# Attention: transposes of the probabilities ahead of the fold and the hash on TensorE

### Which function is being tuned?

```python
q_bits = (np.einsum('bhsd,dk->bhsk', q, proj) > 0).astype(np.int64)
k_bits = (np.einsum('bhsd,dk->bhsk', k, proj) > 0).astype(np.int64)
q_bucket = np.sum(q_bits * powers, axis=-1)
k_bucket = np.sum(k_bits * powers, axis=-1)
mask = q_bucket[:, :, :, None] == k_bucket[:, :, None, :]
scores = np.where(mask, scale * np.matmul(q, k.transpose(0, 1, 3, 2)), -1000000000.0)
attn = np.exp(scores - np.max(scores, axis=-1, keepdims=True))
attn = attn / (np.sum(attn, axis=-1, keepdims=True) + 1e-09)
return np.matmul(attn, v).astype(np.float32)
...
x = attn_out.transpose(0, 2, 1, 3).reshape(B * S, H * D)
x = _moe_ref(x=x, **moe_kwargs)
return _moe2_ref(x=x, **moe2_kwargs)
```

### What does the change do?

In TensorE's program each slot's transposes now stand ahead of the fold and of the hash; they stood behind them. In slots with neither, the order is as before. In the last two bodies some single matmuls (counts, ranks) keep their places ahead of both. No other engine's program changes.

```diff
@@ body() of TensorE @@
                         end.then_inc(source0_done, 1)
+                    if not (last and u == 2 * TPB - 1):
+                        transpose_probs(s, u)
                     if u % TPGR == 1 and not (first and u < 7):
...
                         fold_out(j * 4 + (u - 7) // TPGR, (u - 7) // TPGR % 4, j * 2 + (u - 7) // TPB)
                     if u % TPB == 2 and not last:
                         hash_qk(i + 2, 1 - par)
-                    if not (last and u == 2 * TPB - 1):
-                        transpose_probs(s, u)
```

### What did one profiled run look like?

The page is one execution under the profiler, slowest core; times in us unless marked ns, Lnnn a source line. Parts: engine busy times, 40 slices in busy tenths (PEclk is TensorE's granted clock), DMA queues, the critical chain, the costliest instruction groups (busy, mean ns, idle before and its releaser), DMA issues.

```text
span 715.6 us, 13064 instructions
## 1 busy us (share of the span) xinstructions
PE 702.9 (98%) x4028; PEld 600.8 (84%) x4028; DVE 557.6 (78%) x897; ACT 488.9 (68%) x920; POOL 326.7 (46%) x300
## 2 busy tenths in 40 slices
PE   7999999999999999999999999999999999999996
PEld 4999999999999788888888888888888888888884
DVE  8999999999997687179972353798888788888884
ACT  7888887888887748289963453766666665676663
POOL 7887797798642510000000000364555655466453
PEclk9999999999999999999999999999999999999998
DMA  4215512132063478079970000232322533234221
GB/s 137 73 43 177 165 41 61 38 107 97 25 238 108 137 269 275 0 241 349 349 296 0 0 0 27 76 103 88 117 89 88 167 97 88 92 121 140 88 81 66
DMA packets 40530, 85.05 MB, mean 119 GB/s; under 512 B 5584, under 2 KB 9840, under 8 KB 40496
## 3 DMA queue, kind: packets, MB, share of 16 engines
q1 hardware_dynamic: 37776, 77.01, 32.4%
q0 software_dynamic: 2000, 6.98, 3.0%
q10 hardware_dynamic: 720, 0.64, 0.3%
HBM read 76.82 MB, written 6.68 MB: 117 GB/s over the span
## 4 chain that ended last, share of the span: by engine, by line
PE 95%; DVE 2%; POOL 1%; issue 1%; DMA 1%; ACT 0%
PE psA L1735 18%; PE psA L1628 12%; PE psA L1435 10%; PE ps L1465 9%; PE psA L1441 8%; PE psA L1763 6%; PE psA L1760 6%; PE psA L1759 6%; PE ps L1649 4%; PE ps L1650 4%; PE ps L1655 4%; PE ps L1476 3%; PE psA L1563 1%; PE ps L1573 1%; PE ps L1409 1%; PE ps L1441 1%
## 5 line engine op out<-in xcount | busy, mean ns | idle before, releaser
L611 POOL TENSOR_TENSOR hres<-hexp,hres 128x512 f32<-128x512 f32 x46 | 59.9, 1302 | 297.4 <-DVE hres L1361 200.6
L683 ACT ACTIVATE pTh<-psA 128x384 fp32r<-128x384 f32 x192 | 83.8, 490 | 33.3 <-PE psA L1441 32.1
L978 DVE TENSOR_TENSOR pTl<-psA,pTh 128x384 fp32r<-128x384 f32 x192 | 97.9, 551 | 10.4 <-ACT pTh L683 8.9
L971 DVE TENSOR_SCALAR_CACHE_REDUCE psA<-psA 128x768 f32<-128x768 f32 x96 | 91.8, 956 | 1.3 <-PE psA L1435 1.2
L1435 PE MATMUL psA<-K,Q 128*128 128x384 f32 x384 | 89.7, 355 | 2.2 <-ACT probs L667 1.6
L667 ACT ACTIVATE probs<-psA,negmax 128x768 f32<-128x768 f32 x96 | 87.3, 909 | 0.1
L889 ACT ACTIVATE habs<-psA 128x512 f32<-128x512 f32 x48 | 28.7, 598 | 82.0 <-PE psA L1735 82.0
L1257 DVE TENSOR_TENSOR wil<-rawi,wih 128x512 fp32r<-128x512 f32 x48 | 78.2, 1632 | 0.0
L1241 DVE SCALAR_TENSOR_TENSOR hTl<-psA,hTh 128x512 fp32r<-128x512 f32 x32 | 21.9, 686 | 65.9 <-ACT hTh L788 65.9
L614 POOL TENSOR_TENSOR hsum<-hsum,hres 128x512 f32<-128x512 f32 x46 | 69.5, 1511 | 8.2 <-POOL hres L611 8.2
L1759 PE MATMUL psA<-woh,sh 128*128 128x512 f32 x180 | 70.0, 389 | 0.0
(11 more groups left out here) (260 smaller groups left out, 1688.0 us busy)
## 6 DMA issues: line engine op xcount, KB each, us to landing
w2s<-in_moe_w SPq DMA_DIRECT2D x9, 2048.0 KB, 10.2
w1s<-in_moe_w SPq DMA_DIRECT2D x9, 2048.0 KB, 9.1
rawi<-in_moe_w_in SPq DMA_DIRECT2D x48, 256.0 KB, 2.7
rawo<-in_moe_w_out SPq DMA_DIRECT2D x48, 256.0 KB, 2.8
raw<-in_qk SPq DMA_DIRECT2D x16, 384.0 KB, 3.1
vs<-in_v SPq DMA_DIRECT2D x16, 192.0 KB, 2.4
x_rows<-X SPq DMA_DIRECT2D x1, 1728.0 KB, 6.5
x_rows<-X SPq DMA_DIRECT2D x1, 1512.0 KB, 5.7
```

The source lines that it names most:

```text
L683: nc.scalar.activation(pTh[u // TPGR % 2][:, g * TPH:(g + 1) * TPH, u % TPGR * P:(u % TPGR + 1) * P], turn_ps(s)[:, g, 0:HALF].rearrange(" ...
L971: V.tensor_scalar(psA[u % 2][:, :, 0:HALF], psA[u % 2][:, :, 0:HALF], PENALTY, PENALTY, ALU.min, ALU.min, accum_out=negmax[:, u % 4:u % 4 ...
L978: V.tensor_tensor(pTl[u // TPGR % 2][:, g * TPH:(g + 1) * TPH, cols], turn_ps(s)[:, g, 0:HALF].rearrange("p (t n) -> p t n", t=TPH), pTh[u ...
```

### What were the times without the change?

| what | value |
|---|---|
| median of three runs | 717.47 us (717.38 to 718.15) |
| the profiled execution | 717.51 us, span 715.6 us |
| TensorE matmuls, busy | 702.9 us, 98% of the span |
| VectorE busy | 557.6 us, 78% |
| ScalarE busy | 488.9 us, 68% |
| share of TensorE in the chain that ended last | 95% |
| granted clock, mean | 0.997 |
| VectorE's subtraction (L978), idle before | 10.4 us, of it 8.9 for ScalarE |
| ScalarE's high half (L683), idle before | 33.3 us, of it 32.1 for TensorE |

### What was predicted before the run?

The prediction took TensorE to bound the attention, busy 13.61 of 13.61 us per head. Under 1 us gained in gaps against 1.6 us lost in stalls made about 0.8 us net loss: 718.3 us, within 716.0 to 721.5.

### What happened to the run time?

The edit cost 0.8% of the run time.

| kernel | median | runs | ratio to before, 95% interval |
|---|---|---|---|
| before | 717.49 us | 717.38 to 718.15 | |
| after | 723.20 us | 723.10 to 723.33 | 1.008, 1.0068 to 1.0092 |

What follows compares the result with a forecast made beforehand.

Steps and rivals of the forecast that it cites:

- the term for the new stall: Fold slots: TensorE's earlier transposes wait on VectorE's low half, 0.05 us in each of 32 slots, 1.6 us lost.
- almost no slack left: One fold slot: VectorE's subtraction ends at 128.61; transposes starting at 128.44 reach their second half at 128.7.
- That wait goes, so the subtraction slips by about 0.1 us: Fold slots: inverse product starts 0.3 us later, VectorE's 0.23 us wait for ScalarE goes, subtraction slips about 0.1 us.
- The gaps: TensorE between matmuls: transposes start cheaper behind values, scores pay instead; at most 0.05 us in 16 hash slots, under 1 gained.
- The strongest way to slower: Fold slots: TensorE waits for VectorE, VectorE for the later fold, 0.13 us, 32 times, 721.5 us; chance of slower 0.38.

### Why was the prediction wrong?

The attention runs in 96 slots. In each, TensorE makes scores, a part of the values and six transposes; in every third slot also a fold (three small float32 matmuls), in one of six a hash. The second three transposes overwrite what VectorE reads when it subtracts the low half of the slot before, and so wait for it.

- **The direction of the sum was right, its size was not.** It forecast 718.3 us, 0.8 us slower and no change that counts; the kernel took 723.2 us, 5.7 us slower, outside the range of 716.0 to 721.5.
- **The main cause** is that transposes and fold changed places around a wait. The second three transposes may not be done before VectorE has subtracted the low half of the slot before. While the fold stood ahead, its 0.59 us of matmuls ran during that wait; now TensorE waits first and folds afterwards. In the fold slots the fourth transpose began 0.65 us behind the end of the low half before the change, and 0.07 us after, where the least distance in any slot is 0.05. It is shown by putting only those three behind the fold again: with the transposes ahead of the fold alone the kernel was 4.6 us slower than before, with the second three put back 1.15 us. The rest of the change, transposes ahead of the hash, costs 1.2 us when done alone.
- **The step that failed** is the term for the new stall. The prediction saw it and gave 0.05 us to each of 32 fold slots (the change touches 30, and 14 hash slots for the 16 of the sum), 1.6 us, from one slot's slack. Per slot the mean of the 29 fold slots between 20 and 225 us grew by 0.109 us, 0.04 of it TensorE's own cost of the order; and the loss doesn't stay there. The 43 slots with neither grew by 0.037 us each, 1.6 us together, which the sum had at nothing. For the hash the sum had a gain of under 1 us and no stall; alone it lost 1.2 us.
- **Why there was no slack.** Measured from the start of a slot's scores, the low half ended at 1.68 us in the fold slots and at 1.51 us in those with neither, before the change already. The traces put the 0.17 us down to ScalarE, which copies the group's output in the slot ahead of each fold, so that its high half and VectorE's low half end later just there; no run moved the copy. The fold's 0.59 us covered it. The prediction read that there was almost no slack left, in one slot, and still gave the stall no more than 0.05 us. A second part is VectorE's product with the inverse, which waits for the later fold, 0.34 us in one slot after the change; taking VectorE's subtraction ahead of the product and of the hash's signs, in all but the last two bodies, brought back 2.0 us.
- **"That wait goes, so the subtraction slips by about 0.1 us"**: from the start of the slot's scores, VectorE's subtraction in the fold slots slipped from 3.14 to 3.31 us in the mean, 0.17 us. VectorE has 12.4 of 13.8 us of a head in work, and what it loses on the fold or the hash it hands to the transposes of the slot behind: with the transposes ahead of the hash alone, one slot behind a hash took 2.11 us for 1.98 before.
- **The gaps were right for the hash and missed for the fold.** With no waits at all, a row with the hash behind the transposes is 0.05 us shorter (2.513 for 2.562), the bound that was given, and with the fold behind them 0.04 us longer (2.606 for 2.568), where the prediction expected nothing. The transposes do gain 0.05 us behind the values (0.466 for 0.519), but from the start of the fold to the next matmuls it takes 0.07 more (0.658 for 0.585). The trace shows the weights: behind the values the transposes' load began 0.17 us ahead of their first matmul (121.89 and 122.06), behind the transposes the load of the fold began 0.03 us ahead (124.58 and 124.61); behind the values, before the change, it was 0.17 us for the fold too (128.27 and 128.44). The load of the scores leads by 0.03 us behind the transposes and behind the fold alike. The Trainium skill ("TensorE: Matmul & The Clock Gate", "Step-by-step: what each phase is for") says that TensorE pulls weight loads ahead of matmuls in flight; the loads behind the values agree, those behind the transposes and the fold show little of it.
- **The end of the attention was left out.** In slot 91, a fold slot, VectorE also builds a selection matrix of 0.95 us ahead of its low half. Before, the fold ran over it; afterwards the weight load of the transposes stood idle for 0.72 us, which makes 0.70 us in one slot. Timeline of the kernel before, then of the one after:

```profile
215.31 0.95 DVE L1091 SCALAR_TENSOR_TENSOR pick<-iota_p,key 128x768 bf16<-128x768 f32 x1
...
216.26 1.02 DVE L978 TENSOR_TENSOR pTl<-psA,pTh 128x384 fp32r<-128x384 f32 x2
...
216.43 0.78 PE L1476 MATMUL ps<-foldg,oT 128*128 128x72 f32 x6
...
217.02 0.76 PE L1441 MATMUL psA<-ident_r,probs_bits 128*128 128x128 f32 x6
```

```profile
219.72 0.95 DVE L1091 SCALAR_TENSOR_TENSOR pick<-iota_p,key 128x768 bf16<-128x768 f32 x1
...
220.67 1.01 DVE L978 TENSOR_TENSOR pTl<-psA,pTh 128x384 fp32r<-128x384 f32 x2
...
221.33 0.71 PEld L1441 LDWEIGHTS psA<-ident_r,probs_bits 128*128 128x128 f32 x6 [0.72 <-ACT probs L667]
221.36 0.82 PE L1441 MATMUL psA<-ident_r,probs_bits 128*128 128x128 f32 x6 [0.43 <-DVE pTl L978]
```

  The weight load is put down to ScalarE's probabilities, which were done at 218.86 + 0.21 us or earlier; the matmul's row names VectorE's subtraction, which is the true one. From slot 91 to the end of the attention the change costs 1.4 us of the 5.7; with the transposes ahead of the fold alone 1.3 us are lost there, with the transposes ahead of the hash alone nothing.
- **The strongest way to slower**, both engines waiting for each other in the fold slot at 0.13 us each time, was the right picture and made 721.5 us. That its 4.0 us are near the 4.6 us of the transposes ahead of the fold alone is partly luck: 1.3 of the 4.6 us come at the end of the attention, which it did not have. The hash (1.2 us) was not in it either.

What stays open: how the 3.5 us that came back when the second three transposes were put behind the fold divide between ScalarE's copy and VectorE's order. The two overlap, and so it is not shown how much the copy alone costs; a kernel in which ScalarE copies the output behind the high half was not tried: the values write one buffer, and would wait for the copy instead.

### What carries over to other kernels?

A full engine with no idle time listed is not free to be reordered: ask of each piece of work whether it runs while its neighbour still waits for another engine. Independent work (here the fold) belongs ahead of the work that waits (here the second half of the transposes), and a slack of 0.1 to 0.2 us read in one slot is to be checked in the slot where the other engines have most to do. Here, with TensorE full and VectorE busy for 92% of a head, a wait of 0.2 us on VectorE was not absorbed but handed to the slot behind, so the sum has to count those slots too.

### What did the hardware show that was not expected?

- The cost of the order alone, with VectorE and ScalarE at rest: a fold in float32 behind the transposes and ahead of the scores costs 0.04 us more than the other way round, a hash of 32 columns behind the transposes gains 0.05 us.
- How far a weight load began ahead of its first matmul depended on the matmuls in front: in the mean 0.17 us behind those of 384 columns, 0.03 us behind the transposes of 128 columns, 0.03 us (scores) and 0.08 us (transposes) behind the fold; the hash's own loads, and those behind it, began together with their matmul.
- Busy time of TensorE took in all of the loss: 702.9 to 708.5 us for a span that grew from 715.6 to 721.3. TensorE's waits were found only in the starts of the matmuls, compared slot by slot.
